# Moving the softmax factor from the probabilities to the value products in a two-layer attention and MoE kernel

### Which function is being tuned?

```python
mask = q_bucket[:, :, :, None] == k_bucket[:, :, None, :]
scores = scale * np.matmul(q, k.transpose(0, 1, 3, 2))
scores = np.where(mask, scores, -1000000000.0)
scores = scores - np.max(scores, axis=-1, keepdims=True)
attn = np.exp(scores)
attn = attn / (np.sum(attn, axis=-1, keepdims=True) + 1e-09)
attn_out = np.matmul(attn, v)
...
h = x @ w_in
g = np.where(h >= 1, h, np.where(h <= -1, 0.0, (h + 1) ** 2 / 4))
x = g @ w_out
...
h = x @ w_in2
g = h - np.tanh(h)
return g @ w_out2
```

### What does the change do?

Line 355 goes: the exponents are transposed and multiplied with the values as they are. The inverse row sums of a head (now one vector operation pair per head, not per three tiles) go by DMA to a DRAM scratch row and come back broadcast over 64 partitions; Pool multiplies x_pair by them, once into the rounded x_hi and once in place, and subtracts for x_lo, in two halves at turns 8 and 10 of the next pair. Pool takes the rounding of k from ScalarE, and ScalarE's rounding of x goes except for the last pair. The transposes come 4 turns after the scores, no longer 5; the products and folds 8 and 10, no longer 9 and 11. The last pair is scaled by VectorE.

```diff
-SCALE_LAG = 3
-TRANSPOSE_LAG = 5
-PV_LAG = 9
-FOLD_LAG = 11
+TRANSPOSE_LAG = 4
+PV_LAG = 8
+FOLD_LAG = 10
+FACTOR_LAG = 8
+SCALE_TURNS = [8, 10]
...
+            def store_inv(p, s):
+
+                sp.wait_ge(inv_ready, 2 * p + s + 1)
+                sp.dma_start(factors[2 * p + s, :].rearrange("(q o) -> q o", o=QT), row_inv[:, s, :])\
+                    .then_inc(inv_stored[s], 16)
+
+            def spread_inv(p, s):
+
+                sp.wait_ge(inv_stored[s], 16 * (p + 1))
+                if s == 0:
+                    wait_from(sp, x_scaled, 2 * p)
+                sp.dma_start(inv_wide[s * D:(s + 1) * D, :], factors[bass.ds(2 * p + s, 1), :].broadcast_to([D, S]))\
+                    .then_inc(inv_spread, 16)
...
             def split_k(p, s):
 
+                if not (isinstance(p, int) and p == 0):
+                    pool_round(k_a[:, s, :], k_raw[:, s, :]).then_inc(k_hi_ready, 1)
                 pool.wait_ge(k_hi_ready, 2 * p + s + 1)
...
-            def normalise(p, o):
-
-                wait_alone(pool, inv_ready, 4 * p + o // HT + 1, pool_passed)
-                pool.tensor_scalar(probs[:, o % QT, :], probs[:, o % QT, :], row_inv[:, o % QT:o % QT + 1], 1.0,
-                                   ALU.mult, ALU.mult).then_inc(probs_ready, 1)
-
-            def split_x(p):
-                pool.wait_ge(x_hi_ready, p + 1)
-                pool.tensor_tensor(x_lo_flat[:, bass.ds(rows(p), S)], x_pair[:, :],
-                                   x_hi_flat[:, bass.ds(rows(p), S)].bitcast(F32), ALU.subtract)\
-                    .then_inc(x_ready, 1)
+            def scale_x(p, half):
+
+                cols = slice(half * HT, (half + 1) * HT)
+                wait_alone(pool, folded, 4 * p + 3 + half, pool_passed)
+                wait_alone(pool, inv_spread, 32 * (p + 1), pool_passed)
+                run = bass.ds(rows(p) + half * HALF, HALF)
+                pool.tensor_tensor(x_hi_flat[:, run].rearrange("p (o q) -> p o q", o=HT), x_tiles[:, cols, :],
+                                   inv_tiles[:, cols, :], ALU.mult).then_inc(x_hi_ready, 1)
+                pool.wait_ge(x_hi_ready, 2 * p + half + 1)
+                pool.tensor_tensor(x_tiles[:, cols, :], x_tiles[:, cols, :], inv_tiles[:, cols, :], ALU.mult)\
+                    .then_inc(x_scaled, 1)
+                pool.wait_ge(x_scaled, 2 * p + half + 1)
+                pool.tensor_tensor(x_lo_flat[:, run], x_pair[:, half * HALF:(half + 1) * HALF],
+                                   x_hi_flat[:, run].bitcast(F32), ALU.subtract).then_inc(x_ready, 1)
...
             def transposes(p, o):
-                pe.wait_ge(probs_ready, PT_TILES * p + o + 1)
+                pe.wait_ge(exp_done, PT_TILES * p + o + 1)
...
-            def round_k(p, s, tiles_before):
+            def round_k(p, s):
                 act.wait_ge(qk_loaded[s], 32 * (p + 1))
-                wait_from(act, scores_ready, tiles_before)
                 nc.scalar.activation(k_a[:, s, :], k_raw[:, s, :], ACT.Copy).then_inc(k_hi_ready, 1)
 
-            def round_x(p):
-                act.wait_ge(folded, 4 * (p + 1))
-                nc.scalar.activation(x_hi_flat[:, bass.ds(rows(p), S)], x_pair[:, :], ACT.Copy)\
-                    .then_inc(x_hi_ready, 1)
...
-            def invert(p, k):
-
-                cols = slice((k % 2) * HT, (k % 2 + 1) * HT)
-                dve.wait_ge(exp_done, PT_TILES * p + HT * (k + 1))
-                nc.vector.tensor_scalar(row_den[:, cols], row_sum[:, cols], 1e-9, None, ALU.add).then_inc(den_ready, 1)
-                dve.wait_ge(den_ready, 4 * p + k + 1)
-                nc.vector.reciprocal(row_inv[:, cols], row_den[:, cols]).then_inc(inv_ready, 1)
+            def invert(p, s):
+
+                dve.wait_ge(exp_done, PT_TILES * p + QT * (s + 1))
+                nc.vector.tensor_scalar(row_den[:, s, :], row_sum[:, s, :], 1e-9, None, ALU.add).then_inc(den_ready, 1)
+                dve.wait_ge(den_ready, 2 * p + s + 1)
+                wait_from(dve, inv_stored[s], 16 * p)
+                nc.vector.reciprocal(row_inv[:, s, :], row_den[:, s, :]).then_inc(inv_ready, 1)
...
                 dve.wait_ge(low_ready, 4 * p + k + 1)
-                if k == 0:
-                    wait_from(dve, x_ready, p)
+                if k < 2:
+                    wait_from(dve, x_ready, 2 * p - 1 + k)
```

More of the change, by code:

```diff
@@ L86, in trailing, with build @@
     return None if isinstance(p, int) and p < 0 else (p, o)
-def build(nc, qq, kk, qk, v, mask_consts, weights, out):
+def build(nc, qq, kk, qk, v, mask_consts, weights, factors, out):
     ctx = ExitStack()
@@ L128, in build @@
             row_min = sb("row_min", [P, QT], F32, att)
-            row_sum = sb("row_sum", [P, QT], F32, att)
-            row_den = sb("row_den", [P, QT], F32, att)
-            row_inv = sb("row_inv", [P, QT], F32, att)
+            row_sum = sb("row_sum", [P, 2, QT], F32, att)
+            row_den = sb("row_den", [P, 2, QT], F32, att)
+            row_inv = sb("row_inv", [P, 2, QT], F32, att)
+            inv_wide = sb("inv_wide", [P, S], F32, att)
+            x_tiles = x_pair[:, :].rearrange("p (o q) -> p o q", o=QT)
+            inv_tiles = inv_wide[:, :].rearrange("p (q o) -> p o q", o=QT)
         w = sb("w", [P, FC, 2, CH], F32R)
@@ L172, in build @@
         inv_ready = sem("inv_ready")
-        probs_ready = sem("probs_ready")
+        inv_stored = [sem(f"inv_stored{s}") for s in range(2)]
+        inv_spread = sem("inv_spread")
+        x_scaled = sem("x_scaled")
+        x_last_scaled = sem("x_last_scaled")
+        x_last_hi = sem("x_last_hi")
         part_ready = sem("part_ready")
@@ L264, in pair @@
                 before = isinstance(p, int) and p == PAIRS - 2
+                first = isinstance(p, int) and p == 0
                 sp.wait_ge(qk_split, 2 * p + 2)
@@ L267, in pair @@
                 copy_bits(1)
+                if not first:
+                    store_inv(p - 1, 1)
+                if not last:
+                    load_qk(2 * p + 3, 1)
+                if not first:
+                    spread_inv(p - 1, 1)
                 if last:
                     return
-                load_qk(2 * p + 3, 1)
                 sp.wait_ge(v_split, 2 * p + 1)
@@ L279, in pair, with next_w @@
                 copy_bits(0)
+                store_inv(p, 0)
                 if not before:
                     load_qk(2 * p + 4, 0)
+                spread_inv(p, 0)
                 sp.wait_ge(v_split, 2 * p + 2)
                 load_v(2 * p + 3, 1)
-            with sp.Fori(0, PAIRS - 2) as p:
+            pair(0)
+            with sp.Fori(1, PAIRS - 2) as p:
                 pair(p)
             pair(PAIRS - 2)
-            pair(PAIRS - 1)
             def load_w(c, i):
                 sp.dma_start(stage[:, i, :], weights[c, :, :]).then_inc(w_loaded[i], 16)
+            def next_w(c, i):
+                sp.wait_ge(w_ready, c - 1)
+                load_w(c, i)
             load_w(0, 0)
             load_w(1, 1)
-            with sp.Fori(1, FC) as c2:
+            pair(PAIRS - 1)
+            next_w(2, 0)
+            next_w(3, 1)
+            store_inv(PAIRS - 1, 0)
+            spread_inv(PAIRS - 1, 0)
+            store_inv(PAIRS - 1, 1)
+            next_w(4, 0)
+            spread_inv(PAIRS - 1, 1)
+            next_w(5, 1)
+            with sp.Fori(3, FC) as c2:
                 for i in range(2):
-                    sp.wait_ge(w_ready, 2 * c2 + i - 1)
-                    load_w(2 * c2 + i, i)
+                    next_w(2 * c2 + i, i)
             with sp.Fori(0, TT) as t:
@@ L375, in pair @@
                 for n in range(PT_TILES):
-                    old = trailing(p, n, SCALE_LAG)
-                    if old and not (drain and n >= SCALE_LAG):
-                        normalise(*old)
+                    old = trailing(p, 0, 1)
                     if not drain:
@@ L393, in pair @@
                             scale_q(p + 1, 1)
+                        if old and n in SCALE_TURNS:
+                            scale_x(old[0], SCALE_TURNS.index(n))
                         if n == 11:
                             split_v(p, 1)
[L396 to L401, removed]
+                        if last and n in (4, 5):
+                            split_w(n - 4)
             scale_q(0, 0)
@@ L411, in _ @@
             pair(PAIRS - 1)
-            pair(PAIRS, drain=True)
             pool.wait_ge(scores_ready, PAIRS * PT_TILES)
@@ L508, in early_hidden @@
                     pe.wait_ge(clamp_done, PAIRS * PT_TILES)
-                    pe.wait_ge(x_ready, PAIRS - 1)
+                    pe.wait_ge(x_ready, 2 * (PAIRS - 1))
                 pe.wait_ge(w_ready, f + 1)
@@ L622, in exponent @@
                                      bias=row_min[:, n % QT:n % QT + 1], scale=-1.0,
-                                     accum_out=row_sum[:, n % QT:n % QT + 1]).then_inc(exp_done, 1)
```

(47 more changed lines are left out.)

### What does the profiler show before the change?

The page is one execution under the profiler, slowest core; times in us unless marked ns, Lnnn a source line. Parts: engine busy times, 40 slices in busy tenths (PEclk is TensorE's granted clock), DMA queues, the critical chain, the costliest instruction groups (busy, mean ns, idle before and its releaser), DMA issues.

```text
span 779.2 us, 11744 instructions
## 1 busy us (share of the span) xinstructions
PE 756.5 (97%) x3712; PEld 637.0 (82%) x3712; DVE 436.3 (56%) x757; ACT 355.2 (46%) x701; POOL 321.9 (41%) x267
## 2 busy tenths in 40 slices
PE   4999999999999999999999999999999999999998
PEld 2788888888888888888888888888888888888886
DVE  1999999999997565335343577763222321222213
ACT  2889889889886333334233333342212222121212
POOL 4789889889899996000000165660000000000000
PEclk8999999999999999999999999999999999999999
DMA  5533523523222333000000032220000100010001
GB/s 195 178 111 107 163 76 107 163 76 107 82 81 68 127 131 109 0 1 1 0 1 1 0 109 89 100 82 1 0 1 1 54 0 0 0 54 1 1 0 55
DMA packets 17871, 47.35 MB, mean 61 GB/s; under 512 B 2289, under 2 KB 4465, under 8 KB 17841
## 3 DMA queue, kind: packets, MB, share of 16 engines
q1 hardware_dynamic: 17840, 46.94, 18.6%
HBM read 38.87 MB, written 3.15 MB: 54 GB/s over the span
## 4 chain that ended last, share of the span: by engine, by line
PE 73%; DVE 9%; issue 5%; POOL 5%; ACT 4%; DMA 2%; SPq 1%; DVEq 0%; POOLq 0%; ACTq 0%
PE ps L575 28%; PE ps L498 28%; PE ps L475 5%; DVE g_raw L815 5%; PE ps L489 5%; PE ps L461 2%; PE ps L464 2%; PE ps L432 2%; POOL probs L355 2%; DVE g_mid L812 1%; POOL k_b L340 1%; ACT g_mid L697 1%; ACT g_hi L703 1%; ACT probs L621 1%; DMA k_raw<-kk 1%
## 5 line engine op out<-in xcount | busy, mean ns | idle before, releaser
L498 PE MATMUL ps<-x_hi,w 128*128 128x512 f32 (+1 forms) x768 | 252.1, 390 | 0.0
L823 DVE TENSOR_TENSOR g_lo<-g_raw,g_hi 128x512 fp32r<-128x512 f32 x96 | 70.2, 731 | 244.6 <-ACT g_hi L703 244.6
L703 ACT ACTIVATE g_hi<-g_raw 128x512 fp32r<-128x512 f32 x96 | 60.7, 632 | 289.8 <-PE ps L575 228.0
L498 PEld LDWEIGHTS ps<-x_hi,w 128*128 128x128 f32 x768 | 144.1, 188 | 29.6
L498 PE MATMUL ps<-x_lo,w 128*128 128x512 f32 (+1 forms) x384 | 149.4, 389 | 0.0
L575 PE MATMUL ps<-g_hi,w 128*128 128x512 f32 x384 | 125.9, 389 | 0.3 <-DVE g_lo L823 0.3
L575 PE MATMUL ps<-w,g_hi 128*128 128x512 f32 x384 | 118.3, 389 | 0.0
L312 POOL TENSOR_SCALAR w<-stage 128x1024 fp32r<-128x1024 f32 x32 | 38.2, 1194 | 166.9 <-PE ps L575 165.7
L753 DVE TENSOR_TENSOR p_lo<-ps,p_hi 128x384 fp32r<-128x384 f32 x192 | 97.9, 551 | 9.6 <-ACT p_hi L631 7.8
L355 POOL TENSOR_SCALAR probs<-probs,row_inv 128x768 f32<-128x768 f32 x96 | 86.9, 909 | 23.4 <-DVE row_inv L747 23.4
L631 ACT ACTIVATE p_hi<-ps 128x384 fp32r<-128x384 f32 x192 | 84.7, 489 | 24.5 <-PE ps L475 22.5
(11 more groups left out here) (48 smaller groups left out, 902.8 us busy)
## 6 DMA issues: line engine op xcount, KB each, us to landing
stage<-weights SPq DMA_DIRECT2D x32, 512.0 KB, 3.3
qk_raw<-qk SPq DMA_DIRECT2D x16, 384.0 KB, 3.5
q_raw<-qq SPq DMA_DIRECT2D x16, 384.0 KB, 3.1
k_raw<-kk SPq DMA_DIRECT2D x16, 384.0 KB, 3.8
q_a<-q_b SPq DMA_DIRECT2D x16, 192.0 KB
v_raw<-v SPq DMA_DIRECT2D x16, 192.0 KB, 2.4
out<-stage SPq DMA_DIRECT2D x12, 256.0 KB, 2.1
q_b<-bits SPq DMA_DIRECT2D x16, 54.0 KB
```

The source lines that it names most:

```text
L498: last = nc.tensor.matmul(ps[:, f % H_BANKS, :], w[:, f, wp, k * P:(k + 1) * P], xs[:, k, bass.ds(t * TOK, TOK)], start=(k == 0 and wp == ...
L703: nc.scalar.activation(g_hi[:, slot, :], g_raw[:, slot, :], ACT.Copy).then_inc(g_hi_ready, 1)
L823: nc.vector.tensor_tensor(g_lo[:, slot, :], g_raw[:, slot, :], g_hi[:, slot, :].bitcast(F32), ALU.subtract).then_inc(g_split, 1)
```

### How fast was the old version?

| what | value |
|---|---|
| time, median of 3 runs | 781.04 us (781.0 to 781.43) |
| the profiled execution's own time | 781.19 us |
| its span | 779.2 us |
| TensorE matmul, busy in the span | 756.5 us (97%) |
| VectorE | 436.3 us (56%) |
| ScalarE | 355.2 us (46%) |
| Pool | 321.9 us (41%) |

### What did the forecast say?

It took the attention stage as bound by coupled, nearly full TensorE and VectorE, with transposes waiting for Pool; 1.1 us less in each of about 8 pairs, 9 us, MLP unchanged, gave 772 us, range 766.5 to 777.5.

### Did it help?

About level: a run takes 0.21% less time than it did.

The changed kernel takes 779.61 us (median of 20 runs, 778.14 to 781.00) against 781.12 us before (20 runs, 780.40 to 782.87): a ratio of 0.9979, 95% interval 0.9972 to 0.9986. That is 1.5 us faster; 9 us and a range of 766.5 to 777.5 us had been forecast.

A forecast was written before the change was run, and what follows sets the result against it.

The forecast's parts named there:

- Per-pair gain: Attention stage: with transposes no longer waiting for Pool and less VectorE work, a pair takes 28.1 us, not 29.2.
- Number of pairs: Attention stage: the 1.1 us less was counted in each of about 8 pairs, 9 us in all.
- The drain: End of attention: the factors' DMA round trip delays only the last fold, far ahead of its use; no cost counted.
- The rival that I named: Attention folds: six-element stride makes Pool's multiplications about twice as long, VectorE waits each pair; 788 us; slower had chance 0.07.

### Why was the prediction wrong?

The change spreads the softmax factors by DMA and scales the value products late, on Pool, and for the last pair of heads on VectorE. I forecast 772 us from 781; it took 779.61.

- **Per-pair gain: the size came, the reason was only part of it.** I said that taking Pool's multiplications out of the path between exponents and transposes, with less work for VectorE, would bring a pair from 29.2 to 28.1 us. It fell to 27.96. VectorE's busy time in a pair came to 26.4 us as worked out, but the 28.1 us was put above that without a sum, and that it came so near is in part luck: what ends the gain is TensorE, whose list is full, with 40.00 of 40 us busy from 140 to 180 us. With Pool's multiplications left out of the old kernel, and all else kept, a pair took 28.4 us, and there VectorE had become quicker too, so how much of this the path itself is worth stays open.
- **Number of pairs: the term that was mis-sized.** The sum took "1.1 us less in each of about 8 pairs, 9 us". The time of a pair can be read as the distance between one product that TensorE makes once in each pair, seven times in all. The first of these six distances was 27.0 us before the change and 26.9 after, and both its ends stood 1.3 to 1.4 us later. Only the other five shrank, by 6.2 us in all. With the last pair's scaling left out, the whole change gained 6.3 us (774.93 against 781.23).
- **The drain: the step that failed.** "The DMA round trip of the factors has many turns to hide in, and in the drain it delays only the last fold, far ahead of its use." This put the drain at no cost. The use of the scaled values is indeed late, but VectorE runs its list in order, and behind the last scaling stands its first read of an MLP product out of PSUM. The factors landed 5.4 us after their issue, VectorE waited 3.9 us and then spent 2.9 and 2.3 us on two multiplications; its first read of an MLP product came at 260.22 us. TensorE, with all four PSUM banks of that layer full, stopped for 3.2 us and ran the next 12 products at the lower clock in 4.54 us, not 2.72. This is the main cause of the small gain: it gives back 4.7 us, the difference between 779.61 us and the 774.93 us without that scaling.
- **What in the drain costs.** With the last pair multiplied by the factors of the pair before, and no wait for new ones, the kernel took 775.89 us, 1.0 more than with no last scaling; with the wait kept and the multiplications left out, 778.96 us, 4.0 more. The wait is the larger part. Some of its cost is that two subtractions of VectorE then ran beside Pool's weight work and took 2.1 and 2.5 us, against 1.6 and 1.1 with no last scaling. With the last factors spread ahead of a 512 KB weight fetch the kernel took 776.59 us, so that about 3.0 of the 4.7 us hang on that order; the same swap also kept Pool idle while VectorE made its first multiplication, and both multiplications then took about 1 us.
- **The rival that I named did not come.** It was that Pool's multiplications by the spread factors, read at a stride of six elements, take twice as long and hold VectorE at the folds, for 788 us. They took 1.22 us, not twice 1.018, and VectorE did not stop at the folds in the middle of the stage.

That order matters is in line with the Trainium skill, page "DMA: Bandwidth & Descriptors", section "Queues, rings and completion order": DMAs issued by one sequencer use rings on the same 16 engines, and each engine consumes its descriptors in ring order. The landing of 5.42 us behind the 512 KB weight fetch and 4.00 us ahead of it agrees.

Still open: how the 0.8 us a pair that Pool's multiplications are worth split between TensorE's wait for Pool and VectorE's slower additions; what part of the other 0.4 to 0.5 us a pair comes from the lags, the inversions, the roundings or the new order of the lists; and how the 1.7 us that remain with the swapped order (776.59 - 774.93) split between wait and multiplications. The change also fetches the first two weight chunks ahead of the last pair's loads and has Pool split them a little earlier, and no run tried that alone.

### What carries over to other kernels?

When work moves off the critical path, look at what stands behind it in the same engine's list at the end of the stage: a value that is needed late can still hold up an unrelated step that is needed now. Multiply a per-loop gain only by the rounds that the trace shows to be slow, and check the first and last by themselves. Try issuing a small transfer that ends a chain ahead of a large prefetch (here the swap of two lines was worth 3.0 us). A short stop of TensorE has to be priced with the products that it then runs at the lower clock.

### What did the runs show of the hardware?

- **VectorE beside Pool.** The same 128x384 multiplication with both inputs in SBUF took 0.92 us with Pool idle (last factors spread ahead of the weight fetch), 1.02 us when it began before Pool's 128x1024 subtraction, which then took 2.91 us, and 2.3 to 2.9 us when that subtraction of about 2.4 us had begun first. Even an addition on 6 elements per partition took 2.02 us beside it once, not 0.18, and ended just as Pool's subtraction did (218.07 and 218.04 us, timeline of the kernel after):

```profile
216.05 2.02 DVE L773 TENSOR_SCALAR row_den<-row_sum 128x6 f32<-128x6 f32 x1
```

```profile
215.65 2.39 POOL L417 TENSOR_TENSOR w<-stage,w 128x1024 fp32r<-128x1024 f32 x1
```

  The Trainium skill, page "SBUF — State Buffer", section "Who interferes with whom", says that a VectorE instruction with two SBUF inputs contends with a Pool instruction that reads SBUF. It calls the shared ports an exclusive lock and says that the order of issue decides who blocks. The multiplication that began 0.67 us after Pool's subtraction and ended 0.76 us after it (the run with the factors of the pair before) agrees in the main: all but some 0.16 us of its 0.92 us of work came after Pool's end.
- **The strided multiplication costs VectorE more than Pool.** With one input at a stride of six fp32 elements Pool's multiplication took 1.22 us against 1.015 for the contiguous subtraction of the same size; VectorE's took 0.92 us against 0.56 for a subtraction begun before Pool's work (last factors spread ahead of the weight fetch). That the stride makes the difference was not tried alone.
- **The clock at the start differs between runs of the same code.** The changed kernel and the one with the last factors spread ahead of the weight fetch are the same up to there, yet the profiled run of the first had 0.50 granted from 23 to 25 us and that of the second 1.00 from 21 us on, both after TensorE had begun at about 16 us. The first of the products that come once in each pair stands at 26.49 and 25.77 us: 0.7 us between two like starts, part of the 1.3 to 1.4 us by which the changed kernel is late there (25.09 us before).
